# Slot 0 of a routed expert layer: six tiles' rows by a load and identity products, three by one-hots

**Profiler page.** One profiled execution on the slowest core, in us unless ns is written; L12 is line 12 of the kernel. 1 busy time (PEld: TensorE's weight loads), 2 busy tenths in 40 slices (PEclk: granted clock), 3 DMA queues, 4 the chain that ended last, 5 costly groups with the idle time before them and its releaser, 6 DMA issues.

```text
span 639.7 us, 9836 instructions
## 1 busy us (share of the span) xinstructions
PE 625.9 (98%) x3494; PEld 560.5 (88%) x3495; DVE 294.7 (46%) x777; ACT 246.6 (39%) x518; POOL 76.5 (12%) x119
## 2 busy tenths in 40 slices
PE   8799999999999999999999999999999999999995
PEld 8788999898989898989898998989888888888884
DVE  5576556524512124512124434344567735671681
ACT  5765545522401013301013211322344755773682
POOL 6750000000000000000000001000011231231231
PEclk9999999999999999999999999999999999999998
DMA  8904043106999993210002331032246969594441
GB/s 284 281 21 133 33 128 102 71 1 202 227 268 231 279 261 132 84 47 0 0 0 70 102 107 60 3 129 94 99 151 204 332 232 282 175 352 104 153 156 32
DMA packets 51234, 89.99 MB, mean 141 GB/s; under 512 B 13113, under 2 KB 17721, under 8 KB 51201
## 3 DMA queue, kind: packets, MB, share of 16 engines
q1 hardware_dynamic: 47088, 82.15, 42.1%
q0 software_dynamic: 3440, 7.26, 4.5%
q10 hardware_dynamic: 672, 0.15, 0.1%
HBM read 63.88 MB, written 27.08 MB: 142 GB/s over the span
## 4 chain that ended last, share of the span: by engine, by line
PE 94%; POOL 2%; ACT 2%; DVE 1%; issue 1%; DVEq 0%; POOLq 0%; ACTq 0%
PE ps_y L1064 31%; PE ps_h L1064 29%; PE ps_y L1138 10%; PE ps_h L1138 10%; POOL w_lo_a L461 2%; PE ps_o L1021 2%; PE ps_s L985 2%; PE ps_s L1153 2%; PE ps_s L1041 1%; PE ps_h L1086 1%; PE ps_o L1118 1%; PE ps_h L973 1%; PE ps_t L1000 1%; PE ps_t L1127 1%; PE ps_t L1031 1%
## 5 line engine op out<-in xcount | busy, mean ns | idle before, releaser
L647 ACT ACTIVATE ht_hi<-ps_h 128x384 fp32r<-128x384 f32 (+1 forms) x104 | 48.5, 467 | 239.1 <-PE ps_h L1064 229.9
L1064 PE MATMUL ps_h<-xt_hi,w_hi_a 128*128 128x384 f32 (+1 forms) x400 | 130.9, 327 | 0.0
L1064 PE MATMUL ps_h<-xt_hi,w_lo_a 128*128 128x384 f32 (+1 forms) x400 | 129.4, 324 | 0.0
L1064 PE MATMUL ps_h<-xt_lo,w_hi_a 128*128 128x384 f32 (+1 forms) x400 | 129.4, 323 | 0.0
L1064 PE MATMUL ps_y<-w_hi_a,ht_hi 128*128 128x512 f32 x288 | 115.6, 402 | 0.5 <-POOL w_lo_a L461 0.5
L1064 PE MATMUL ps_y<-w_hi_a,ht_lo 128*128 128x512 f32 x288 | 112.7, 391 | 0.0
L1064 PE MATMUL ps_y<-w_lo_a,ht_hi 128*128 128x512 f32 x288 | 112.5, 391 | 0.0
L861 DVE SCALAR_TENSOR_TENSOR ht_lo<-ps_h,ht_hi 128x384 fp32r<-128x384 f32 (+1 forms) x104 | 54.7, 526 | 119.8 <-ACT ht_hi L647 119.7
L1064 PEld LDWEIGHTS ps_h<-xt_hi,w_hi_a 128*128 128x128 f32 x400 | 75.4, 188 | 0.5 <-DVE ht_lo L861 0.2
L1064 PEld LDWEIGHTS ps_h<-xt_lo,w_hi_a 128*128 128x128 f32 x400 | 75.4, 188 | 0.4
L1064 PEld LDWEIGHTS ps_h<-xt_hi,w_lo_a 128*128 128x128 f32 x400 | 75.3, 188 | 0.0
(11 more groups left out here) (155 smaller groups left out, 853.4 us busy)
## 6 DMA issues: line engine op xcount, KB each, us to landing
raw<-u SPq DMA_DIRECT2D x40, 512.0 KB, 4.0
x_sorted<-xg SPq DMA_DIRECT2D x4, 4112.0 KB, 43.2
raw<-w SPq DMA_DIRECT2D x32, 512.0 KB, 4.1
x<-u SPq DMA_DIRECT2D x24, 512.0 KB, 6.5
vt<-v SPq DMA_DIRECT2D x17, 256.0 KB, 2.9
xg<-x_sorted POOLq DMA_DIRECT2D x12, 257.0 KB
kt<-k SPq DMA_DIRECT2D x8, 384.0 KB, 4.7
x_sorted<-xg SPq DMA_DIRECT2D x1, 2313.0 KB, 41.3
```

The lines of the kernel that those rows point to most:

```text
L647: a.activation(ht_hi[:, pos, 0:P * tiles], ps_h[:, pos % 2, 0:P * tiles], ACT.Relu).then_inc(h_hi_done, 1)
L1064: ins = mm(dst, hi_lo[l], rhs_hi_lo[r], start=(first and n == 0), stop=(last and n == 2))
```

**Starting point.**

| what | value |
|---|---|
| median of three runs | 642.59 us |
| profiled execution, its own time | 641.48 us |
| its span | 639.7 us |
| PE busy | 625.9 us, 98% of the span |
| VectorE, ScalarE, GpSimd busy | 294.7, 246.6, 76.5 us |
| chain that ended last | PE 94%, GpSimd 2%, ScalarE 2%, VectorE 1%, issue 1% |
| last dense product ends, first product of slot 0 starts | 473.35 us, 484.63 us |
| PE busy in 473 to 484 us | 10.68 of 11.00 us |
| granted clock in 460 to 510 us | 1.00 |

**Reference program.**

```python
# 1. attention: 2 x 8 heads, 576 positions, head size 64, window of 64
scores = q @ k.T / sqrt(64); mask = (rel >= 0) & (rel < 64)
x = softmax(where(mask, scores, -1e9)) @ v              # rows: 1152 x 512
# 2. four dense experts, F = 1024
p = domain_probs / (domain_probs.sum(-1) + 1e-9)
x = sum(p[:, e] * (relu(x @ w1[e]) @ w2[e]) for e in range(4))
# 3. eight routed experts, F = 1024: each active row goes through one of them
active = x @ w_skip > 0
e_idx = argmax(x @ w_gate);  gate = max(softmax(x @ w_gate))
out = x;  out[active] += gate * (relu(x @ u1[e_idx]) @ u2[e_idx])
```

**Modification.** Six tiles (0 to 5) no longer get one-hots and takes. As soon as tile 5's rows are in `x_sorted`, GpSimd loads the first 128 rows of the list into `xg`, and PE adds their transpose to `ps_o` by four products with the identity, at the start of the tail. Tiles 6, 7 and 8 keep their one-hots and takes, in buffers of their own; the one-hot of tile 6 is made beside the last dense expert and that of tile 7 after it. Three filler products of 128x128 stand before the last take and three behind it. On all three engines slot 0 now stands ahead of the loops over the experts, and the wait for the slot counts (`slots_ready`) comes after it; PE has the body of a slot in five places in place of two.

```diff
-    TAIL = [("take", 0), ("take", 1), ("route", "turn", NT - 1), ("take", 2), ("route", "logits", NT - 1)]
-    TAIL += [("take", 3), ("take", 4), ("route", "rank", NT - 1), ("count",)]
-    TAIL += [("take", t) for t in range(5, NT)]
-    MATCHES = 5
+    LATE = NT - 3
+    TAIL = [("early_rows",), ("route", "turn", NT - 1), ("take", LATE), ("route", "logits", NT - 1)]
+    TAIL += [("take", LATE + 1), ("route", "rank", NT - 1), ("count",), ("fill", 3), ("take", NT - 1), ("fill", 3)]
+    MATCHES = NT - LATE
...
-        if c == CHUNKS - 1:
-            for t in range(MATCHES):
-                at.setdefault(7 + 3 * t, []).append(("match", t))
...
+                if t == LATE:
+                    at.setdefault(start + 7, []).append(("match", t))
...
+                if t == LATE - 1:
+
+                    pool.wait_ge(listed, 16 * LATE)
+                    pool.dma_start(xg[:], x_sorted[0:P, :]).then_inc(early_landed, 16)
+                    pool.wait_ge(early_landed, 16)
...
             pool.wait_ge(listed, 16 * NT)
+            pool.wait_ge(early_taken, 1)
             load_rows(row_1)
...
-                slot(s0, extra)
+                if points is EXTRA_FIRST:
+
+                    slot(0, extra)
+                    act.wait_ge(slots_ready, 1)
+                packed = act.value_load(slots_packed[0:1, bass.ds(e, 1)], min_val=1, max_val=PACK * PACK - 1)
...
+            match(NT - 2)
             weights_lo(E1, KC, 0)
             for what in TAIL:
                 if what[0] == "route":
-                    if what[1] == "rank":
-                        for t in range(MATCHES, NT - 1):
-                            match(t)
                     route(*what[1:])
             match(NT - 1)
...
-            def fill(n):
+            def fill(n, tile=xr[:, 0, :]):
 
                 for _ in range(n):
-                    mm(ps_h[:, 0, 0:P], xr[:, 0, :], xr[:, 0, :], start=True, stop=True)
+                    mm(ps_h[:, 0, 0:P], tile, tile, start=True, stop=True)
...
+            def early_rows():
+
+                pe.wait_ge(early_landed, 16)
+                for c in range(KC):
+                    last = mm(ps_o[:, P * c:P * c + P], xg[:, P * c:P * c + P], ident[:], start=(c == 0), stop=False)
+                last.then_inc(early_taken, 1)
+
             def take(t):
 
-                pe.wait_ge(matched, t + 1)
+                pe.wait_ge(matched, t - LATE + 1)
...
+            def routed(e, par):
+                packed = pe.value_load(slots_packed[0:1, bass.ds(e, 1)], min_val=1, max_val=PACK * PACK - 1)
+                s0 = pe.snap(packed // PACK, min_val=0, max_val=PACK - 2)
+                s1 = pe.snap(packed % PACK, min_val=1, max_val=PACK - 1)
+                with pe.Fori(s0, s1) as s:
+                    slot(s, e, par)
+
+            slot(0, 0, 0)
             pe.wait_ge(slots_ready, 1)
...
+            packed_0 = pe.value_load(slots_packed[0:1, 0:1], min_val=1, max_val=PACK * PACK - 1)
+            slots_0 = pe.snap(packed_0 % PACK, min_val=1, max_val=PACK - 1)
+            with pe.If(slots_0 > 1):
+                with pe.Fori(1, slots_0) as s:
+                    slot(s, 0, 0)
+            with pe.Fori(0, E2 // 2 - 1) as e2:
+                routed(e2 * 2 + 1, 1)
+                routed(e2 * 2 + 2, 0)
+            routed(E2 - 1, 1)
```

More of the change, by code:

```diff
@@ L258, in build_block @@
         w2_hi_done, w2_split = sem("w2_hi_done"), sem("w2_split")
-        matched, taken = sem("matched"), sem("taken")
+        matched = sem("matched")
         scores_ready, scores_masked = sem("scores_ready"), sem("scores_masked")
@@ L270, in build_block @@
         slots_ready = sem("slots_ready")
+        early_landed, early_taken = sem("early_landed"), sem("early_taken")
         xg_landed, first_ids_landed = sem("xg_landed"), sem("first_ids_landed")
@@ L673, in routed @@
             def routed(e, par, more, points=EXTRA):
-                packed = act.value_load(slots_packed[0:1, bass.ds(e, 1)], min_val=1, max_val=PACK * PACK - 1)
-                s0 = act.snap(packed // PACK, min_val=0, max_val=PACK - 2)
-                s1 = act.snap(packed % PACK, min_val=1, max_val=PACK - 1)
                 def extra(n):
@@ L682, in extra @@
                         weights_hi(e + (E1 + 1), i, 1 - par, points is EXTRA)
-                slot(s0, extra)
+                if points is EXTRA_FIRST:
+                    slot(0, extra)
+                    act.wait_ge(slots_ready, 1)
+                packed = act.value_load(slots_packed[0:1, bass.ds(e, 1)], min_val=1, max_val=PACK * PACK - 1)
+                s0 = act.snap(packed // PACK, min_val=0, max_val=PACK - 2)
+                s1 = act.snap(packed % PACK, min_val=1, max_val=PACK - 1)
+                if points is EXTRA:
+                    slot(s0, extra)
                 with act.If(s0 + 1 < s1):
@@ L709, in _ @@
             turn_slot(0, ps_o)
-            act.wait_ge(slots_ready, 1)
             routed(0, 0, True, EXTRA_FIRST)
@@ L830, in match @@
             def match(t):
-                if t >= MATCHES:
-                    dve.wait_ge(taken, t - MATCHES + 1)
                 dve.wait_ge(dve_step, steps[0])
-                d.tensor_scalar(in_slot[:, t % MATCHES, :], slot_row[:], dest_f[:, t:t + 1], None,
+                d.tensor_scalar(in_slot[:, t - LATE, :], slot_row[:], dest_f[:, t:t + 1], None,
                                 ALU.is_equal).then_inc(matched, 1)
@@ L898, in routed @@
             def routed(e, par, more, points=EXTRA):
-                packed = dve.value_load(slots_packed[0:1, bass.ds(e, 1)], min_val=1, max_val=PACK * PACK - 1)
-                s0 = dve.snap(packed // PACK, min_val=0, max_val=PACK - 2)
-                s1 = dve.snap(packed % PACK, min_val=1, max_val=PACK - 1)
                 def extra(n):
@@ L906, in extra @@
                             weights_lo(e + (E1 + 1), i, 1 - par, raw_more if points is EXTRA and i >= KC else raw)
-                slot(s0, extra)
+                if points is EXTRA_FIRST:
+                    slot(0, extra)
+                    dve.wait_ge(slots_ready, 1)
+                packed = dve.value_load(slots_packed[0:1, bass.ds(e, 1)], min_val=1, max_val=PACK * PACK - 1)
+                s0 = dve.snap(packed // PACK, min_val=0, max_val=PACK - 2)
+                s1 = dve.snap(packed % PACK, min_val=1, max_val=PACK - 1)
+                if points is EXTRA:
+                    slot(s0, extra)
                 with dve.If(s0 + 1 < s1):
@@ L956, in _ @@
             weights_lo(E1, KC + 3, 0)
-            dve.wait_ge(slots_ready, 1)
             routed(0, 0, True, EXTRA_FIRST)
@@ L1111, in dense @@
                             beside(at, Y0 + FC * i + f)
+            def early_rows():
[3 more added lines that the diff above has]
+                last.then_inc(early_taken, 1)
             def take(t):
-                pe.wait_ge(matched, t + 1)
+                pe.wait_ge(matched, t - LATE + 1)
                 for c in range(KC):
-                    last = mm(ps_o[:, P * c:P * c + P], x[:, t, P * c:P * c + P], in_slot[:, t % MATCHES, :],
-                              start=(t == 0 and c == 0), stop=(t == NT - 1 and c == KC - 1))
-                last.then_inc(taken if t < NT - 1 else xs_ready, 1)
+                    last = mm(ps_o[:, P * c:P * c + P], x[:, t, P * c:P * c + P], in_slot[:, t - LATE, :],
+                              start=False, stop=(t == NT - 1 and c == KC - 1))
+                if t == NT - 1:
+                    last.then_inc(xs_ready, 1)
             def turn_slot(s):
@@ L1189, in _ @@
                     take(what[1])
+                elif what[0] == "early_rows":
+                    early_rows()
+                elif what[0] == "fill":
+                    fill(what[1], ident[:])
                 elif what[0] == "route":
@@ L1197, in _ @@
             pe.wait_ge(w1_split, KC * (E1 + 2))
-            pe.wait_ge(slots_ready, 1)
[L1199 to L1206, removed]
+            def routed(e, par):
[5 more added lines that the diff above has]
+            slot(0, 0, 0)
+            pe.wait_ge(slots_ready, 1)
+            packed_0 = pe.value_load(slots_packed[0:1, 0:1], min_val=1, max_val=PACK * PACK - 1)
[7 more added lines that the diff above has]
+            routed(E2 - 1, 1)
 def kernel(q, k, v, moe_domain_probs, moe_w1, moe_w2, moe2_w_skip, moe2_w_gate, moe2_w1, moe2_w2):
```

**After the run.** The edit hardly moved the run time (-0.16%).

The change makes the kernel about 0.9 us faster, not 3.3. Over 22 runs each the median went from 642.05 to 641.19 us, a ratio of 0.9984 with a 95% interval of 0.9979 to 0.9990. Two later sets of the same change gave 0.9984 (0.9973 to 0.9995) and 0.9985 (0.9974 to 0.9996).

What follows compares the result with a forecast made beforehand. Slot 0's start, after `xs_hi`, was taken as the bound, with PE gapless behind it and ScalarE's last weight piece as the other bound in the tail. 642.6 - 3.3 = 639.3 us, range 638.6 to 640.7.

Steps and rivals of the forecast that it cites:

- That the tail gets 3.3 us shorter: Between dense products and slot 0: `xs_hi` ends near 481.3 us and slot 0 starts there, 3.3 us earlier than 484.63.
- The takes: On PE in the tail: six takes of 0.89 us each go, one group of identity products of the same size comes.
- the earlier turn of the last tile: Last tile's routing in the tail starts one take earlier; its reciprocal ends near 478.75 us, not 479.63.
- the ranking step with no one-hots ahead of it: In the tail, the ranking step follows the reciprocal at once, near 478.8 us; before, three one-hots stood between, start 480.35.
- the last one-hot: In the tail: done near 479.55 us, 0.77 us from the ranking step's start to its own end.
- The last take: On PE at the tail's end: ends near 480.5 us, a take costing 0.89 us, with fillers fitting in PE's wait.
- The other bound that was named: ScalarE's last weight piece in the tail waits for a transfer, runs from 479.60 to 480.66 us, left alone by the change.
- That every microsecond won in the tail comes off the end whole: Behind the tail PE works without a gap to the end, so the 3.3 us should come off the end whole.
- the weights come ahead of PE's need: VectorE's `xs_lo` and slot 0's weights come two to three microseconds earlier, ahead of PE's need.
- That PE's clock stays: On PE in the tail: an unspoken assumption; the prediction names no clock change and gives it no size.
- That nothing else moves: Outside the tail: the sum takes only 3.3 us off; the early load is far ahead of its use, beside dense products.
- The strongest way to a slower kernel: PE stalls for instructions at five slot bodies and more jumps; two 2.8 us stalls give 644.9 us; slower by over 0.2%: 0.04.

**Why the prediction was right in direction and wrong in size.**

The prediction was 639.3 us, 3.3 us less than a kernel before taken at 642.6; measured were 641.2 us against 642.05. Faster was right, but by about a quarter of the size, 0.9 us. The main cause is that slots 0 and 1, the two behind the tail, took 1.2 us longer, because ScalarE came late in both. The steps of the prediction:

- **That the tail gets 3.3 us shorter.** Nearly right. With nine one-hots and takes, 11.28 us lay between the last dense product and slot 0; with the change 8.27 us in two profiles of three, 3.0 us less. The takes, the earlier turn of the last tile (0.72 us earlier, forecast 0.88) and the ranking step with no one-hots ahead of it came close to the forecast; the last one-hot was ready 6.27 us behind the dense products, forecast 6.20. Two sizes explain most of the 0.3 us lacking. The last take, with nothing of its kind behind it, took 1.11 us in the chain, not 0.89. And with slot 0 ahead of the loops PE starts it 0.15 us behind `xs_hi`, before 0.04; that small cost came with the old tail too. The other bound that was named, ScalarE's last weight piece, is not the cause: it waited 1.36 us for its transfer and ended at 482.3, about when the last take did, but in the kernel with slot 0 ahead on PE alone it did not wait, ended 1.3 us before ScalarE's next step (`xs_hi`) began, and the tail was 8.27 us all the same.
- **That every microsecond won in the tail comes off the end whole. This is the step that failed.** The forecast read from the gapless chain on PE that PE alone bounds slots 0 and 1. It was gapless with little to spare: slots 0 and 1 took 24.8 us before and 25.6 to 26.4 us with the change, 1.2 us more on average of three profiles. In the kernel before, ScalarE had the hidden values of slot 1 ready 0.23 us before PE took them, and in slot 0 the high parts of the second half of them 0.59 us before; anything that made them later than that had to show. There are two causes.
  - *Placement, the larger one, 0.6 to 0.76 us.* With the first slot's code ahead of the loops over the experts, ScalarE's wait for the counts and its value load for expert 0 come between slots 0 and 1. It idles 1.30 us there in place of 0.42, and the hidden values of slot 1 are ready 0.78 us later into the slot, 0.55 us more than there was room for. With that placement alone, in the old kernel, slot 1 took 13.10 us in place of 12.34 and the kernel was 0.11% slower (ratio 1.0011, interval 1.0002 to 1.0021). With it taken back on ScalarE and VectorE and kept on PE, slot 1 took 12.50 us and the kernel 640.63 us. The two engines were always moved together; that it is ScalarE that counts is read from the chain. The diff shows this move plainly, but the prediction named jumps on PE alone. The Trainium skill, "Advanced Engine Details and Errata", section "Control Flow Timing", gives about 51 ns for a branch and 108 ns for one with a comparison. The trace is of that size, with pieces of 0.14 and 0.06 us at the line of ScalarE's branch; but that branch stood there before, so the 0.88 us more of idle time belong to the wait, the load and the arithmetic on what it loads, and no run parts these.
  - *Transfers, 0.5 to 1.0 us in two profiles of three.* The next expert's weights did not come earlier by as much as slot 0 did. ScalarE waited 1.05 and 1.57 us for the third of four pieces (landing 5.95 and 6.42 us after its buffer came free) and took the hidden values late; with slot 0 ahead on PE alone it waited 0.83 us. Slot 0 was longer by 0.50, 0.98 and 0.29 us, in each case 0.54 to 0.59 us less than the wait. With each of the four transfers halved, the wait was gone and slot 0 took 12.42 us. The forecast said that the weights come ahead of PE's need, by two to three microseconds; that was worked out for the weights of slot 0 only.
- **That PE's clock stays.** Not spoken of, and it did not hold in one profile of three: the granted clock fell to 0.50 from about 478.8 to 482.3 us, and the tail took 9.68 us. Ahead of the fall PE was busy for 3.79 of 4.00 us and then 0.91 of 1.00, with the last tile's 9-column and 8-column products and a wait in it; in the other two profiles the same stretches have 3.78 and 3.79, 0.92 and 0.91 us, and the clock stayed at 1.00. So why it fell in this one stays open. The three fillers ahead of the last take stand behind those products and came after the fall. The Trainium skill, "TensorE: Matmul & The Clock Gate", section "What's actually happening", says that the gate knows two levels, 1.2 and 2.4 GHz, set by how busy PE has been; the trace agrees on the levels, with 1.00 and 0.50 in windows of half a microsecond, while the equal busy times just given don't tell the profile with the fall from those without. How often the clock fell is only hinted at: 15 of 38 runs of the change have a mean granted clock of 0.995 or less, as that profile has, and none of 67 runs of the kernel before lie under 0.996; the mean also counts the idle end, so this is no proof. Nor are those 15 runs slower: their median is 641.17 us, that of the other 23 641.35.
- **That nothing else moves.** Nearly. From the end of the filler products with which PE opens to the end of the dense products the change takes 0.18 us more (466.45 against 466.28 us, means of three); the one-hot of tile 6 stands right ahead of VectorE's addition of tile 7, for which PE waited 0.51 us in place of 0.27. From the third slot on, the means of three profiles differ by 0.27 us (130.78 against 130.51), nearly all behind PE's last product, where the profiles of one kernel scatter by up to 0.4 us.
- **The strongest way to a slower kernel**, stalls of PE at its added bodies and jumps, did not occur: with them and without the other engines' move, slots 0 and 1 took 12.74 and 12.50 us (before 12.45 and 12.34), and the former is the transfer. The 2.8 us per stall were borrowed from a small load, and no run shows a stall of that kind.

The sum closes with three profiles of each: the tail gained 3.01, 3.01 and 1.60 us, mean 2.5; slots 0 and 1 gave back 1.2; the rest of the kernel 0.4 to 0.5. That leaves 0.9 us, and the medians differ by 0.9 to 1.3 us. Of the 2.4 us between forecast and measured gain, half is thus the failed step, 0.3 us the tail's sizes, some 0.5 us the one fall of the clock, whose share in all runs isn't known, and the rest lies outside these stages. The single pair of profiles, 641.48 and 641.41 us, said nothing of it, since the opening filler products took 5.78 us in one and 6.93 in the other, which is chance and not the program: in further profiles the kernel before had 5.71 and 7.21 us, the change 7.01 and 5.74.

**What to carry to other kernels.**

An engine that is busy without a gap proves only that the others kept up at the present pace: before counting time won in front of it as time off the end, measure how early the others' last needed results come in the stretch behind, and whether the transfers would come earlier too. In the kernel before, 0.23 us of room against 0.78 us of delay would have told it. Code that is moved across a loop's head moves waits and value loads on every engine, so look at each one at its new place and move it only where it pays, here on PE alone. Filler products that stand behind the stretch in which the engine thins out can come too late: when the clock had fallen, three of them took 1.48 us in place of 0.77 and held up the very product that they stand before. Whether fillers ahead of that stretch would have kept the clock up was not tried.

**What the runs showed of the hardware that was not expected.**

- The 36 opening passes of 128 columns took between 5.71 and 7.21 us in eleven profiles, among them three of the unchanged kernel before and three of the change; the passes follow each other some 0.22 us apart at first and half as far later, and only the moment of the doubling differs. The granted clock reads 1.00 throughout this stretch. One profile a side can therefore mislead by over a microsecond.
- The 512 KB transfers of weights landed 5.95 and 6.42 us after their buffer was free in slot 0, with three of them issued within 2.9 us (before 4.3) and the row loads beside them, where their median over the whole span is 4.5 and 4.8 us. That the crowding is the reason is not shown. In the profile of the halved transfers with the loops back the next wait, 0.94 us, stood one slot later.
- Once slot 0 was 1.4 us later by the fallen clock, it waited for no transfer and took 12.45 us: of the 1.41 us lost in the tail, 0.5 us came back in slot 0 against the first profile.
